# Routing of a top-1 expert layer: ranks by scans, block counts by shift, second weights' subtraction behind the gathers

### Which function is being tuned?

```python
def _moe2_ref(x, modality_id, w_gate, modality_bias, w1, w2):   # N, D, E, F = 3072, 512, 8, 1024
    logits = x @ w_gate + modality_bias[modality_id]
    e_idx = np.argmax(logits, axis=1)
    logits_s = logits - logits.max(-1, keepdims=True)
    probs = np.exp(logits_s)
    probs /= probs.sum(-1, keepdims=True) + 1e-09
    gate_w = probs[np.arange(N), e_idx]
    for e in range(E):
        mask = e_idx == e
        h = np.maximum(x[mask] @ w1[e], 0.0)
        out[mask] = gate_w[mask, None] * (h @ w2[e])
    return out.astype(np.float32)
```

### Which lines change?

The one-hot choice is stored expert-major; a scan along the 24 tiles, restarted at every expert by a mask, gives running counts of each partition. Two products of eight columns take its last column: one with all ones gives an expert's total, one with the strict triangle gives the tokens of the partitions before. Blocks are (count + 127) >> 7, their ends a scan over eight columns, and the rank is running count + base. TensorE also gets plain products on constants, whose result nobody reads, before, between and after (4, 7 and 6 of them). The gate sum stands between the scan and the wait for the counts, its reciprocal behind the slots, and the flags of used blocks behind the payload. On GpSimd the two copies of patterns become two settings of the mask, and the subtraction of the second weights' pieces moves behind the first two gathers. The diff leaves out semaphore names and the constant table.

```diff
@@ -313,15 +310,16 @@
         r_exp = sb("r_exp", [P, TILES, E], F32, routing)
         r_key = sb("r_key", [P, TILES, E], F32, routing)
         r_min = sb("r_min", [P, TILES], F32, routing)
-        r_onehot = sb("r_onehot", [P, TILES, E], F32R, routing)
+        r_onehot = sb("r_onehot", [P, E, TILES], F32, routing)
+        r_mask = sb("r_mask", [P, E, TILES], F32, routing)
+        r_running = sb("r_running", [P, E, TILES], F32, routing)
         r_gate = sb("r_gate", [P, TILES], F32, routing)
-        r_count = sb("r_count", [P, E], F32, routing)
-        r_full = sb("r_full", [P, E, TILES], F32, routing)
-        r_needed = sb("r_needed", [P, E], F32, routing)
+        r_blocks_i = sb("r_blocks_i", [P, E], I32, routing)
         r_blocks = sb("r_blocks", [P, E], F32, routing)
-        r_ends = [sb(f"r_ends{i}", [P, 4 + E], F32, routing) for i in range(2)]
+        r_ends = sb("r_ends", [P, E], F32, routing)
         r_start = sb("r_start", [P, E], F32, routing)
-        r_rank = sb("r_rank", [P, TILES, E], F32, routing)
+        r_base = sb("r_base", [P, E], F32, routing)
+        r_rank = sb("r_rank", [P, E, TILES], F32, routing)
         r_slot = sb("r_slot", [P, TILES], F32, routing)
         r_slot_i = sb("r_slot_i", [P, 3, TILES], I32, routing)
         r_slot_f = sb("r_slot_f", [P, 2, TILES], F32, routing)
...
@@ -635,19 +633,18 @@
-            pe.wait_ge(onehot_ready, 1)
-            onehot = r_onehot[:].rearrange("p t e -> p (t e)")
-            pe.wait_ge(patterns_ready, 2)
-            nc.tensor.matmul(banks[1][:, 0:TILES * E], ones_r[:], onehot, start=True, stop=True)\
-                .then_inc(counts_ready, 1)
-            nc.tensor.matmul(banks[0][:, 0:TILES * E], before_r[:], onehot, start=True, stop=False,
-                             skip_group_check=True)
-            for t in range(TILES - 1):
-                after = TILES - 1 - t
-                m = nc.tensor.matmul(banks[0][:, (t + 1) * E:TILES * E], ones_r[:],
-                                     r_onehot[:, t:t + 1, :].to_broadcast([P, after, E]), start=False,
-                                     stop=(t == TILES - 2), skip_group_check=True)
-            m.then_inc(ranks_ready, 1)
+            def keep_busy(n):
+
+                for _ in range(n):
+                    nc.tensor.matmul(bank_out[:, 0:2 * P], ident, cst[:, 0:2 * P], start=True, stop=True)
+
+            keep_busy(4)
+            pe.wait_ge(running_ready, 1)
+            for n, pattern in enumerate(("ones", "before")):
+                m = nc.tensor.matmul(banks[1][:, n * E:(n + 1) * E], C(pattern), r_running[:, :, TILES - 1],
+                                     start=True, stop=True)
+            m.then_inc(counts_ready, 1)
+            keep_busy(7)
             for t in range(TILES):
                 if t % SUM_TILES == 0:
@@ -656,6 +653,7 @@
                                      r_payload[:, t].rearrange("p a b -> p (a b)"),
                                      start=(t == 0), stop=(t == TILES - 1))
             m.then_inc(slots_summed, 1)
+            keep_busy(6)
             def transpose_rows(j, s, visit):
...
@@ -970,11 +968,10 @@
             pool.wait_ge(logit_copied, opened(TILES))
             pool.wait_ge(x2_stored, opened(16 * TILES))
             pool.wait_ge(const_late_in, CONST_LATE_IN)
-            for pattern, name in ((before_r, "before"), (ones_r, "ones")):
-                nc.gpsimd.tensor_copy(pattern[:], C(name)).then_inc(patterns_ready, 1)
+            nc.gpsimd.memset(r_mask[:, :, 1:], 1.0).then_inc(mask_ready, 1)
+            nc.gpsimd.memset(r_mask[:, :, 0:1], 0.0).then_inc(mask_ready, 1)
             nc.gpsimd.memset(rows[:], 0.0).then_inc(rows_zeroed, 1)
             pool.wait_ge(rows_zeroed, 1)
-            split_low(pool, 2, 0, 0, POOL_PIECES[2])
             pool.wait_ge(table_ready, 1)
             pool.wait_ge(x2_stored, opened(16 * TILES))
 
@@ -992,6 +989,7 @@
 
             gather(0)
             gather(1)
+            split_low(pool, 2, 0, 0, POOL_PIECES[2])
             pool.wait_ge(e_xT, opened(1))
             gather(2)
 
@@ -1182,10 +1180,6 @@
 
             dve.wait_ge(x2_stored, opened(16 * TILES))
             dve.wait_ge(logit_copied, opened(TILES))
-            for i in range(2):
-                step(nc.vector.memset(r_ends[i][:, 0:4], 0.0))
-            step(nc.vector.memset(r_expert[:], 0.0))
-            step(nc.vector.tensor_copy(r_values[:, :, 0], C("tokenid")))
             done(nc.vector.tensor_reduce(r_max[:], logits[:], AX_X, ALU.max))
             nc.vector.tensor_tensor(r_shift[:], logits[:], per_tile(r_max[:]), ALU.subtract).then_inc(shifted_ready, 1)
 
@@ -1193,51 +1187,40 @@
             done(nc.vector.scalar_tensor_tensor(r_key[:], r_key[:], -float(E), per_expert(C("expert")),
                                                 ALU.mult, ALU.add))
             done(nc.vector.tensor_reduce(r_min[:], r_key[:], AX_X, ALU.min))
-            nc.vector.tensor_tensor(r_onehot[:], r_key[:], per_tile(r_min[:]), ALU.is_equal).then_inc(onehot_ready, 1)
-            dve.wait_ge(onehot_ready, 1)
-
-            dve.wait_ge(counts_ready, 1)
-            done(nc.vector.tensor_reduce(r_count[:], banks[1][:, 0:TILES * E].rearrange("p (t e) -> p e t", e=E),
-                                         AX_X, ALU.add))
-
-            count = r_count[:].unsqueeze(2).to_broadcast([P, E, TILES])
-            done(nc.vector.tensor_tensor(r_full[:], count, C("blockfirst").unsqueeze(1).to_broadcast([P, E, TILES]),
-                                         ALU.is_gt))
-            done(nc.vector.tensor_reduce(r_needed[:], r_full[:], AX_X, ALU.add))
-            step(nc.vector.tensor_scalar(r_blocks[:], r_needed[:], 1.0, None, ALU.max))
-            done(nc.vector.tensor_scalar(r_ends[0][:, 4:], r_needed[:], 1.0, None, ALU.max))
-            for i, shift in enumerate((1, 2, 4)):
-                a, b = r_ends[i % 2], r_ends[1 - i % 2]
-                done(nc.vector.tensor_tensor(b[:, 4:], a[:, 4:], a[:, 4 - shift:4 + E - shift], ALU.add))
-            ends = r_ends[1][:, 4:]
-            done(nc.vector.tensor_tensor(r_start[:], ends, r_blocks[:], ALU.subtract))
-
+            done(nc.vector.tensor_tensor(r_onehot[:].rearrange("p e t -> p t e"), r_key[:], per_tile(r_min[:]),
+                                         ALU.is_equal))
+            dve.wait_ge(mask_ready, 2)
+            nc.vector.tensor_tensor_scan(r_running[:].rearrange("p e t -> p (e t)"),
+                                         r_mask[:].rearrange("p e t -> p (e t)"),
+                                         r_onehot[:].rearrange("p e t -> p (e t)"), 0.0, ALU.mult, ALU.add)\
+                .then_inc(running_ready, 1)
+            step(nc.vector.memset(r_expert[:], 0.0))
+            step(nc.vector.tensor_copy(r_values[:, :, 0], C("tokenid")))
             dve.wait_ge(exp_ready, 1)
             done(nc.vector.tensor_reduce(r_gate[:], r_exp[:], AX_X, ALU.add))
             done(nc.vector.tensor_scalar(r_gate[:], r_gate[:], 1e-9, None, ALU.add))
+
+            dve.wait_ge(counts_ready, 1)
+            done(nc.vector.tensor_scalar(r_blocks_i[:], banks[1][:, 0:E], float(P - 1), None, ALU.add))
+            done(nc.vector.tensor_scalar(r_blocks_i[:], r_blocks_i[:], 7, None, ALU.logical_shift_right))
+            done(nc.vector.tensor_scalar(r_blocks[:], r_blocks_i[:], 1.0, None, ALU.max))
+            done(nc.vector.tensor_tensor_scan(r_ends[:], C("ones")[:, 0:E], r_blocks[:], 0.0, ALU.mult, ALU.add))
+            done(nc.vector.tensor_tensor(r_start[:], r_ends[:], r_blocks[:], ALU.subtract))
+            done(nc.vector.scalar_tensor_tensor(r_base[:], r_start[:], float(P), banks[1][:, E:2 * E],
+                                                ALU.mult, ALU.add))
+            done(nc.vector.tensor_tensor(r_rank[:], r_running[:], r_base[:].unsqueeze(2).to_broadcast([P, E, TILES]),
+                                         ALU.add))
+            done(nc.vector.tensor_tensor(r_rank[:], r_rank[:], r_onehot[:], ALU.mult))
+            done(nc.vector.tensor_reduce(r_slot[:], r_rank[:].rearrange("p e t -> p t e"), AX_X, ALU.add))
+            done(nc.vector.tensor_scalar(r_slot_i[:, 0], r_slot[:], -1.0, None, ALU.add))
+            step(nc.vector.tensor_scalar(r_slot_i[:, 1], r_slot_i[:, 0], P - 1, None, ALU.bitwise_and))
+            done(nc.vector.tensor_scalar(r_slot_i[:, 2], r_slot_i[:, 0], 7, None, ALU.logical_shift_right))
+            done(nc.vector.tensor_copy(r_slot_f[:], r_slot_i[:, 1:3]))
+
             done(nc.vector.reciprocal(r_gate[:], r_gate[:]))
             done(nc.vector.tensor_copy(r_gate_hi[:], r_gate[:]))
             step(nc.vector.tensor_copy(r_values[:, :, 1], r_gate_hi[:].bitcast(F32)))
             step(nc.vector.tensor_tensor(r_values[:, :, 2], r_gate[:], r_gate_hi[:].bitcast(F32), ALU.subtract))
-            step(nc.vector.tensor_tensor(used_of[:], C("iota32"), ends[:, E - 1:E].to_broadcast([P, 32]), ALU.is_lt))
-
```

(34 more changed lines are left out.)

### What does the profiler show before the change?

How to read it: one execution, slowest core, us unless ns; L and a number is a source line. 1 busy time by engine, 2 the same in 40 slices (tenths; PEclk the granted TensorE clock), 3 DMA queues, 4 the chain that set the end, 5 groups by cost and what they waited for, 6 DMA issues and landing times.

```text
span 1087.0 us, 19443 instructions
## 1 busy us (share of the span) xinstructions
PE 1029.1 (95%) x5925; PEld 843.3 (78%) x5926; DVE 710.4 (65%) x745; ACT 535.8 (49%) x850; POOL 690.8 (64%) x505
## 2 busy tenths in 40 slices
PE   5889999999999999999999999579999999999995
PEld 5667778888888888888888887558888888888884
DVE  5899997878777877888788875843534435344221
ACT  2666566557655765485558666122423324334211
POOL 3689779887987898789878999323414234244111
PEclk9899989999999999999999999589999999999998
DMA  9511111121112111211101005235516052450100
GB/s 339 191 40 73 44 39 40 39 73 45 39 39 77 39 39 39 77 39 39 41 36 39 1 1 194 78 110 193 177 42 193 26 193 91 141 193 29 40 28 16
DMA packets 29816, 87.20 MB, mean 80 GB/s; under 512 B 4300, under 2 KB 4428, under 8 KB 27216
## 3 DMA queue, kind: packets, MB, share of 16 engines
q1 hardware_dynamic: 21440, 67.82, 17.6%
q0 software_dynamic: 4880, 12.59, 3.4%
q10 hardware_dynamic: 3456, 6.29, 1.5%
HBM read 76.20 MB, written 13.89 MB: 83 GB/s over the span
## 4 chain that ended last, share of the span: by engine, by line
PE 83%; DVE 8%; POOL 3%; issue 2%; ACT 2%; DMA 1%; SPq 0%; ACTq 0%; DVEq 0%; POOLq 0%
PE bank L549 21%; PE bank L682 15%; PE bank L704 15%; PE bank L559 14%; PE bank L563 7%; DVE work L1076 3%; PE bank L691 2%; PE bank L487 2%; PE bank L518 2%; PE bank L588 1%; PE bank L666 1%; PE bank L514 1%; PE bank L526 1%; POOL work L928 1%; DVE work L1086 1%
## 5 line engine op out<-in xcount | busy, mean ns | idle before, releaser
L1076 DVE RECIPROCAL work<-work 128x256 f32<-128x256 f32 x192 | 328.5, 1731 | 46.4 <-POOL work L928 46.4
L928 POOL TENSOR_TENSOR work<-work 128x512 f32<-128x512 f32 x96 | 143.3, 1492 | 62.6 <-ACT work L762 62.4
L559 PE MATMUL bank<-wout_hi,g_hi 128*128 128x512 f32 x384 | 156.7, 408 | 1.0 <-issue 1.0
L988 POOL DMA_INDIRECT out<-e_y_sb,slot_token x29 | 29.7, 1023 | 192.9 <-ACT e_y_sb L880 191.8
L559 PE MATMUL bank<-wout_lo,g_hi 128*128 128x512 f32 x384 | 151.3, 394 | 0.0
L940 POOL TENSOR_TENSOR g_lo<-work,g_hi 128x512 fp32r<-128x512 f32 x96 | 128.6, 1339 | 23.4 <-ACT g_hi L777 23.4
L777 ACT CAST g_hi<-work 128x512 fp32r<-128x512 f32 x96 | 59.9, 624 | 158.8 <-DVE work L1086 158.8
L933 POOL TENSOR_TENSOR work<-work 128x512 f32<-128x512 f32 x96 | 131.5, 1370 | 8.8 <-ACT work L770 7.6
L936 POOL TENSOR_TENSOR work<-work 128x512 f32<-128x512 f32 x96 | 130.0, 1354 | 7.5
L682 PE MATMUL bank<-w_parts,x_hi 128*128 x464 | 123.3, 398 | 2.9 <-DVE x_lo L1272 2.9
L704 PE MATMUL bank<-w_parts,h_hi 128*128 x464 | 118.1, 396 | 2.3 <-DVE h_lo L1279 2.3
(11 more groups left out here) (147 smaller groups left out, 1698.9 us busy)
## 6 DMA issues: line engine op xcount, KB each, us to landing
raw<-in_moe_w SPq DMA_DIRECT2D x16, 2048.0 KB, 8.5
att<-in_heads SPq DMA_DIRECT2D x20, 1024.0 KB, 4.8
x_scratch<-tile_rows ACTq DMA_DIRECT2D x24, 256.0 KB, 2.2
win_raw<-in_moe_w_in SPq DMA_DIRECT2D x8, 512.0 KB, 11.4
wout_raw<-in_moe_w_out SPq DMA_DIRECT2D x8, 512.0 KB, 13.8
first_att<-in_heads SPq DMA_DIRECT2D x6, 512.0 KB, 9.3
att<-in_heads SPq DMA_DIRECT2D x2, 512.0 KB, 5.6
rows<-x_scratch,slot_token POOLq DMA_INDIRECT x32, 3.4
```

What stands on the lines that cost most here:

```text
L559: nc.tensor.matmul(acc[c][:], g_hi[:, f % 2, c * P:(c + 1) * P], wt[:, f, :], start=(f == 0 and n == 0), stop=False)
L928: nc.gpsimd.tensor_tensor(h_den[:, s], h_den[:, s], h_q2[:, s], ALU.add).then_inc(den_ready, 1)
L1076: nc.vector.reciprocal(den, den).then_inc(recip_done, 1)
```

### How fast was the old version?

| | |
|---|---|
| time, median of 3 runs | 1084.42 us (1083.35 to 1084.75) |
| profiled execution, its own time | 1088.84 us |
| its span | 1087.0 us |
| mean granted TensorE clock | 0.971 |
| busy: PE, PEld, DVE, ACT, POOL | 95%, 78%, 65%, 49%, 64% |
| chain that ended last: PE, DVE, POOL | 83%, 8%, 3% |

### What was predicted before the run?

The prediction took VectorE's chain of small dependent operations, then the 4.67 us gather, then TensorE at half clock as the bound. Table 5.4 us plus clock 0.7 gave 6.1 us, 1084.4 to 1078.3 us, range 1076.3 to 1081.0.

### Faster or slower?

Run time stayed within half a per cent, down by 0.39%.

Over 20 runs of each kernel, the changed one takes 1082.82 us (1080.68 to 1085.08) and the kernel before 1086.02 us (1083.35 to 1090.59). The ratio is 0.9961, 95% interval 0.9951 to 0.9972: faster by 4.2 us (3.0 to 5.3), where 6.1 us had been forecast; the two medians differ by 3.2 us, inside that interval. The median of before over 20 runs is 1.6 us above that of its first three, on which the forecast stood. So the absolute time lies 4.5 us above the forecast of 1078.3 us and outside its range, which ended at 1081.0.

A forecast was written before the change was run, and what follows sets the result against it.

The forecast's parts named there:

- The main cause: Between last logits and table: GpSimd's subtraction of the second weights stalls VectorE's three block-end adds, 4.70 us; moving it gains 4.5.
- Its mechanism: In the block-end adds on VectorE: GpSimd holds an SBUF port that an add with two SBUF operands needs.
- The table 5.4 us earlier: From last logits to the slot table: the stall's 4.5 us and about 1.0 us of smaller terms, against 706.8.
- The stall's term: At the block ends: three adds of 4.70 us become one scan of 0.2, a gain of 4.5 us.
- The small terms: VectorE's routing chain: cheaper 192-column operations, settings and gate sum leaving, less a 0.4 us scan and a wait; about 1.0 us.
- The clock gives back 0.7 us: First up-product: added idle matmuls may recover clock, 7.20 us towards 5.46; 0.7 of 1.7 us counted, as TensorE idles in the gather.
- Nothing behind the first products: Behind the gathers: GpSimd's subtractions may hold up VectorE's two, but first hidden rows are wanted later; nothing counted.
- The way to the other side: Half-clock idle matmuls delay counts and slot sums; GpSimd holds VectorE's first-row subtraction up to 4.7 us; ends near 1085 us.

### Why was the prediction partly right?

**The main cause stands.** The gain comes from moving GpSimd's subtraction of the second weights behind the first two gathers. The prediction took the three adds' 4.70 us for a stall by that subtraction. With this move alone the kernel before took 0.996 of its time (0.9943 to 0.9978), the whole change 0.9961 (0.9951 to 0.9972). From the last router logits to the table of slots, for which all gathers wait, the move alone is worth 3.80 us of the change's 4.33. With the subtraction put back into the changed kernel, 3.99 of the 4.33 us were gone. In the whole time more than half of the gain was gone: 0.9984 (0.9968 to 1.0).

**Its mechanism was too narrow.** The prediction said the adds were held because they have two SBUF inputs. With the subtraction put back, the operations held were a shift and a maximum with one SBUF input, 2.06 and 2.27 us for 0.17. What went free read PSUM, or PSUM and one SBUF tile: the subtraction of the first rows took 0.69 us beside GpSimd. The Trainium skill has a rule for this in "SBUF — State Buffer", Who interferes with whom: VectorE and GpSimd share a port pair that one instruction holds whole, and copies, casts and scalar operations in a two-port mode take it as well as those with two SBUF inputs beside a GpSimd instruction that reads SBUF. The traces agree in which operations were held and which were not; no trace shows the mode of an operation.

**The sum was too large, in three terms.**

- *The table 5.4 us earlier.* It came 4.33 us earlier. The stall's term was right: booked at 4.5 us, it gave 4.53, the adds' 4.70 having become one scan of 0.17. The small terms are the step that failed here: booked at a gain of 1.0 us, they cost 0.20 together (4.5 and 1.0 make 5.5 us, where the prediction wrote 5.4). The four small settings (0.29) and the gate's sum (0.60) did leave the chain. But from the one-hot choice to the ends of the blocks, without the adds, the chain now took 3.02 us for 2.49, and from the base to the slots 1.63 for 1.06. The prediction had the one-hot choice and the slot sum at their old price and the scan at 0.4 us. Stored expert-major they took 0.62 us each for 0.36 and 0.35, the scan took 0.56, and VectorE waited 0.62 us for the counts.
- *The clock gives back 0.7 us*, by 17 products on constants whose result nobody reads. This step failed in sign: from the table to the first down-product the changed kernel took 0.44 us more than the kernel before (23.89 for 23.45). Without the 17 products it took 23.56, so they account for 0.33 of it. The first up-product (a block's product with the first weights) took 8.16 us for 7.20. These products do bring the clock up, but it fell again at about 704.0 us, at the end of the first transposes and after 1.90 us of idling in the gather. It stood at half for the first 5.2 us of the up-product, 3.1 before. Without the 17 products the up-product took 7.36 us. With four more, which cut the idling to 0.21 us, it took 5.78 at full clock, and the stretch from table to down-product was 2.38 us shorter. So the prediction was right that this was to be had, and that the gap in the gather endangers it; it took a part of the gain for likely where the gap left none. Over the whole kernel these runs don't decide: without the products it took 0.9969 of the time before (0.9952 to 0.9987), with them 0.9961. "TensorE: Matmul & The Clock Gate" in the Trainium skill, What's actually happening, has the clock at half by default and released by activity; the traces agree in the two levels, 0.50 and 1.00.
- *Nothing behind the first products.* Not foreseen: 0.69 us, some 0.025 us in each step from one block to the next. The change took 24 columns out of the constants, 96 bytes ahead of every tile in SBUF. With these put back as unused space the stretch took 336.40 us, about the 336.42 of before, and not 337.11.

1.07, 1.14 and 0.69 us make 2.9 us, what parts the 6.1 forecast from the 3.2 of stretches and medians. The other 1.6 us of the absolute miss come from the base: three runs of before gave 1084.42 us, twenty gave 1086.02. That part is the luck of three runs; from the better base the same sum would have given 1079.9 us, still 2.9 too low.

**The way to the other side didn't happen.** The fear was that GpSimd's moved subtraction would hold VectorE's of the first rows. It did overlap it and didn't hold it. It held VectorE's own subtraction of weights, 3.87 us for 2.35, which ended at 709.2 us, before the first hidden rows came at 711.1; the prediction had counted nothing for that, and rightly.

### What carries over to other kernels?

When a small operation takes many times what its neighbour takes, look at what GpSimd does in the same stretch before shortening the chain: here moving one call gave as much as the whole change, and the rewritten routing without that move won 0.34 us up to the table. Price a changed layout on both sides, since a step of 24 elements made two operations 0.26 and 0.27 us longer and a shift of 96 bytes cost 0.69 us. Products that only keep TensorE's clock up pay if they reach to the work that shall profit; here one gap of 1.9 us left them without use for the product behind it.

### What did the runs show of the hardware?

- A VectorE operation of 0.17 us over eight columns took up to 2.27 us beside a GpSimd instruction of 2.3 us that reads two SBUF tiles, also when it has one SBUF input. GpSimd seems to be held in turn: in the changed kernel the third gather's issue, during VectorE's subtraction of weights, took 1.82 us for 1.00; no run was made to test this.
- Reading or writing 192 elements with a step of 24 (96 bytes) took 0.62 us, with unit step 0.36 and 0.35. The Trainium skill, "SBUF — State Buffer", Door 1: The DMA port swizzle, has SBUF in lines of 16 bytes with a penalty when each access opens a new one; the two rows fit.
- The place of tiles in SBUF, moved by 96 bytes, changed the pace of the blocks by 0.2% (12.28 us a block for 12.25) with the same instructions.
- In four traces TensorE idled 1.90 to 2.38 us between the last unread product and the first transposes, and its clock was at half again when the first up-product began. With 0.21 us of idling, in one trace, it stayed at full.
